# Hash marks by twelve rows of bits instead of a table of codes, and DMA transposes issued by another engine

### What does this kernel compute?

```python
q_bits = (einsum('bhsd,dk->bhsk', q, proj) > 0)      # 6 bits for each token
k_bits = (einsum('bhsd,dk->bhsk', k, proj) > 0)
mask = q_bucket[..., :, None] == k_bucket[..., None, :]   # the 6 bits as a number
scores = where(mask, scale * q @ k.T, -1e9)
attn = softmax(scores); x = attn @ v                 # 16 heads, 768 tokens, 64 wide
# x as 1536 x 512
h = x @ w_in;  x = (h * tanh(softplus(h))) @ w_out   # 512 -> 2048 -> 512, "first mixture"
h = x @ w_in2; s = h * softmax(h)                    # 512 -> 1024, "second mixture"
out = (layer_norm(s) * g_ln) @ w_out2                # -> 1536 x 512
```

### What does the change do?

- The code table and its matmuls go. The projection columns now hold each bit's sum twice for each side (`BITROWS` goes from 32 to 32 + 2 x 12 = 56), and one VectorE pass over the bits, `bits * factor[2] + factor[3]`, gives twelve rows of marks for each side of each half, so that a differing bit adds a huge positive number to the negated score. Two VectorE mark passes a head become one, the four mark DMAs carry 12 rows instead of 64, and the other mark rows are zeroed once.
- q is multiplied by -SCALE on GpSimd: one more pass over 128 x 768 a head, in front of the two that split q and k.
- VectorE's row pass writes the (negated, capped) scores to SBUF (`held`, float32, in place of `junk`, bfloat16) while it takes their minimum. ScalarE's exponential reads `held`. TensorE refills a score bank after VectorE's pass (`s_max`) instead of after the exponential (`s_exp`), and VectorE's pass waits for the exponential two tiles back.
- The first head is made in another order: two banks of bit sums, two passes for bits, four for marks, all parts by engines and none by DMA.
- SyncE issues both DMA transposes of the second mixture, between them its output stores.

```diff
-    nc.vector.tensor_scalar(marks[:, HALF * half:HALF * half + HALF], pm[:, 0:HALF],
-                            -EPS, None, ALU.max).then_inc(s_mk, 1)
+    nc.vector.tensor_scalar(marks[0:BITROWS], bits[0:BITROWS], factor[2][0:BITROWS],
+                            factor[3][0:BITROWS], ALU.mult, ALU.add).then_inc(s_mk, 1)
...
-def code_sums(i, half):
-    nc.tensor.matmul(code_bank(i, half), codes_sb[:, half, :], bits[:],
-                     start=True, stop=True).then_inc(s_code, 1)
...
     dve.wait_ge(s_sc, n + 1)
-    upto(s_max, dve, n - 1)
-    nc.vector.tensor_scalar(junk[:, j % 2], ps[j % 2][:, :, 0:HALF], -SCALE, None, ALU.mult,
-                            ALU.min, accum_out=nmax[:, j % 2:j % 2 + 1]).then_inc(s_max, 1)
+    upto(s_exp, dve, n - 1)
+    nc.vector.tensor_scalar(held[:, j % 2].rearrange("p (a n) -> p a n", a=2), ps[j % 2][:, :, 0:HALF],
+                            FLOOR, None, ALU.min, ALU.min,
+                            accum_out=nmax[:, j % 2:j % 2 + 1]).then_inc(s_max, 1)
...
-                         ps[jj % 2][:, :, 0:HALF], ACT.Exp, bias=nmax[:, jj % 2:jj % 2 + 1],
-                         scale=SCALE, accum_out=rowsum[:, jj // QT, jj % QT, 0:1]).then_inc(s_exp, 1)
+                         held[:, jj % 2].rearrange("p (a n) -> p a n", a=2), ACT.Exp,
+                         bias=nmax[:, jj % 2:jj % 2 + 1], scale=-1.0,
+                         accum_out=rowsum[:, jj // QT, jj % QT, 0:1]).then_inc(s_exp, 1)
...
-    upto(s_exp, pe, n - 1)
+    upto(s_max, pe, n - 1)
...
+    nc.gpsimd.tensor_scalar(qk_raw[:, s], qk_raw[:, s], factor[0], None, ALU.mult).then_inc(s_scaled, 1)
+    pool.wait_ge(s_scaled, i)
     nc.gpsimd.tensor_copy(qk_hi[:, s], qk_raw[:, s]).then_inc(s_hi, 1)
...
     for to, row in ((q_lm, MARKS * half), (k_hm, 32 + MARKS * half)):
         sp.dma_start(to[DH:DH + MARKS, s, cols].bitcast(F32),
                      marks[row:row + MARKS].bitcast(F32)).then_inc(s_md, 16)
...
-                    for e in (1, 0):                      # ScalarE
-                        act.wait_ge(s_plane[e], t + 1)
-                        upto(s_word[e], act, 2 * t)
-                        act.dma_start(turned(e)..., plane(e), transpose=True).then_inc(s_turn[e], 16)
...
+                    for e in (1, 0):                      # SyncE, with the stores between
+                        sp.wait_ge(s_plane[e], t + 1)
+                        upto(s_word[e], sp, 2 * t)
+                        sp.dma_start(turned(e)..., plane(e), transpose=True).then_inc(s_turn[e], 16)
```

More of the change, by code:

```diff
@@ L43 @@
 SCALE = float(DH) ** -0.5
-A, EPS = float(2 ** 120), float(2.0 ** -40)
-BITROWS = 32
+BIG, FLOOR = float(2.0 ** 80), float(2.0 ** 79)
+MARKS = 2 * NBITS
+BITROWS = 32 + 2 * MARKS
 FIRST_PAD = 96
@@ L112, in build @@
         s_lo0 = sem("first_qk_lo_half")
+        s_scaled = sem("pool_qk_scaled")
         s_hi = sem("qk_hi_ready")
@@ L158, in build @@
             qk_lo = sb(att, "qk_lo", [P, 2, SEQ], F32R)
-            marks = sb(att, "marks", [P, SEQ], F32R)
-            bits = sb(att, "bits", [P, HALF], F32R)
+            marks = sb(att, "marks", [P, HALF], F32R)
+            bits = sb(att, "bits", [P, HALF], F32)
             p_both = sb(att, "p_both", [P, 2, P], F32R)
@@ L174, in build @@
             pt_lo = sb(att, "pt_lo", [P, 2, QT, 2, P], F32R)
-            junk = sb(att, "junk", [P, 2, 2, HALF], BF16)
+            held = sb(att, "held", [P, 2, SEQ], F32)
             proj_raw = sb(att, "proj_raw", [P, 2, BITROWS], F32)
+            factors_sb = sb(att, "factors_sb", [P, 4], F32)
             nmax = sb(att, "nmax", [P, 2], F32)
@@ L190, in build @@
             LOAD = 16
+            factor = [factors_sb[:, k:k + 1] for k in range(4)]
             PLACED_HI, PLACED_LO, MARKED = 4 * 16, 2 * 16, 4 * 16
@@ L462, in place_hi, with place_marks @@
                         sp.dma_start(to.bitcast(F32), qk_hi[DH:P, s].bitcast(F32)).then_inc(s_dh[s], 16)
-                def place_marks(i, s, half):
+                def place_marks(i, s):
                     if not exists(i, NHEAD):
                         return
-                    sp.wait_ge(s_mk, 2 * i + half + 1)
+                    sp.wait_ge(s_mk, i)
                     upto(s_sc, sp, QT * (i - 1))
[L469 to L472, removed]
+                    for half in range(2):
+                        cols = slice(HALF * half, HALF * half + HALF)
+                        for to, row in ((q_lm, MARKS * half), (k_hm, 32 + MARKS * half)):
+                            sp.dma_start(to[DH:DH + MARKS, s, cols].bitcast(F32),
+                                         marks[row:row + MARKS].bitcast(F32)).then_inc(s_md, 16)
                 def spread_inverse(i, h):
@@ L531, in body @@
                         load_qk(i + 4, h)
[L532 removed]
+                        place_marks(i + 2, h)
                 for t in range(NPAIR):
@@ L572, in split_qk @@
                         upto(s_dh[s], pool, PLACED_HI * (head - 1 + s))
-                        pool.wait_ge(s_dl[s], PLACED_LO * head)
+                        upto(s_dl[s], pool, PLACED_LO * (head - 1 + s))
+                    nc.gpsimd.tensor_scalar(qk_raw[:, s], qk_raw[:, s], factor[0], None, ALU.mult).then_inc(s_scaled, 1)
+                    pool.wait_ge(s_scaled, i)
                     nc.gpsimd.tensor_copy(qk_hi[:, s], qk_raw[:, s]).then_inc(s_hi, 1)
@@ L699, in _ @@
                 act.wait_ge(c_proj, 16)
+                act.wait_ge(c_first, 16)
                 act.wait_ge(c_zero, 4)
-                nc.scalar.activation(p_both[:, :, 0:BITROWS], proj_raw[:], ACT.Copy).then_inc(c_phi, 1)
-                nc.scalar.activation(p_up[:, :, 0:BITROWS], proj_raw[:], ACT.Copy).then_inc(c_phi, 1)
+                for to in (p_both, p_up):
+                    nc.scalar.activation(to[:, :, 0:BITROWS], proj_raw[:], ACT.Copy, scale=factor[1]).then_inc(c_phi, 1)
                 for half, ready in enumerate((s_hi0, s_hi)):
@@ L711, in _ @@
                 nc.scalar.activation(q_hh[0:DH, 0], qk_hi[0:DH, 0], ACT.Copy).then_inc(s_first_a, 1)
-                nc.scalar.activation(k_hl[0:DH, 0], qk_hi[DH:P, 0], ACT.Copy).then_inc(s_first_a, 1)
[L713 to L717, removed]
+                act.wait_ge(s_bits0, 1)
+                nc.scalar.activation(minus_lo[:], bit_bank(0, 0)[DH:DH + BITROWS], ACT.Copy,
+                                     scale=-1.0).then_inc(s_neg0, 1)
+                act.wait_ge(s_bits, 1)
+                nc.scalar.activation(minus_lo_2, bit_bank(0, 1)[DH:DH + BITROWS], ACT.Copy,
+                                     scale=-1.0).then_inc(s_neg, 1)
+                nc.scalar.activation(k_hl[0:DH, 0], qk_hi[DH:P, 0], ACT.Copy).then_inc(s_first_a, 1)
+                act.wait_ge(s_lo0, 1)
+                act.wait_ge(s_lo, 1)
+                nc.scalar.activation(k_hl[DH:P, 0], qk_lo[DH:P, 0], ACT.Copy).then_inc(s_first_a, 1)
                 exp(0, 0)
@@ L745, in _ @@
             def _(dve):
+                for to in (q_lm, k_hm):
+                    nc.vector.memset(to[DH:P].bitcast(F32), 0.0).then_inc(c_rows, 1)
+                dve.wait_ge(c_first, 16)
                 dve.wait_ge(c_phi, 1)
-                nc.vector.tensor_tensor(p_both[:, :, DH:DH + BITROWS], proj_raw[:], p_both[:, :, 0:BITROWS],
-                                        ALU.subtract).then_inc(c_plo, 1)
+                nc.vector.scalar_tensor_tensor(out=p_both[:, :, DH:DH + BITROWS], in0=proj_raw[:], scalar=factor[1],
+                                               in1=p_both[:, :, 0:BITROWS], op0=ALU.mult,
+                                               op1=ALU.subtract).then_inc(c_plo, 1)
                 for half, (hi, lo) in enumerate(((s_hi0, s_lo0), (s_hi, s_lo))):
@@ L759, in bit, with mark @@
                     dve.wait_ge(s_neg, i + 1)
-                    if isinstance(i, int) and i == 0:
-                        dve.wait_ge(c_one, 1)
+                    if isinstance(i, int) and i == 1:
+                        dve.wait_ge(s_mk0, 4)
+                    upto(s_mk, dve, i - 1)
                     nc.vector.tensor_tensor(bits[0:BITROWS], pm[0:BITROWS, 0:HALF], minus_lo[:],
                                             ALU.is_gt).then_inc(s_bit, 1)
-                def mark(i, half):
+                def mark(i):
                     if not exists(i, NHEAD):
                         return
-                    dve.wait_ge(s_code, 2 * i + half + 1)
-                    if half == 0:
-                        upto(s_md, dve, MARKED * (i - 1))
-                    nc.vector.tensor_scalar(marks[:, HALF * half:HALF * half + HALF], pm[:, 0:HALF],
-                                            -EPS, None, ALU.max).then_inc(s_mk, 1)
+                    dve.wait_ge(s_bit, i + 1)
+                    upto(s_md, dve, MARKED * (i - 1))
+                    nc.vector.tensor_scalar(marks[0:BITROWS], bits[0:BITROWS], factor[2][0:BITROWS],
```

(94 more changed lines are left out.)

55 lines of the change are left out of this document (24 added, 31 removed).

### Where does the old version spend its time?

The page is one execution under the profiler, slowest core; times in us unless marked ns, Lnnn a source line. Parts: engine busy times, 40 slices in busy tenths (PEclk is TensorE's granted clock), DMA queues, the critical chain, the costliest instruction groups (busy, mean ns, idle before and its releaser), DMA issues. The chain is left out here.

```text
span 631.0 us, 10527 instructions
## 1 busy us (share of the span) xinstructions
PE 622.6 (99%) x3396; PEld 539.8 (86%) x3396; DVE 453.8 (72%) x855; ACT 397.5 (63%) x733; POOL 190.9 (30%) x171
## 2 busy tenths in 40 slices
PE   8999999999999999999999999999999999999997
PEld 5899999999999988888888888888888878888886
DVE  4898989999889967976566555576666657475652
ACT  5898898888889966764454444565555345454452
POOL 6248668676867620000000000000000023232330
PEclk9999999999999999999999999999999999999999
DMA  7686999878687422330000000011110022323231
GB/s 216 184 211 174 225 238 215 207 201 209 176 228 180 96 60 64 110 103 18 0 1 0 1 1 2 18 50 51 51 49 19 1 67 68 84 68 84 66 83 51
DMA packets 51957, 61.97 MB, mean 98 GB/s; under 512 B 30032, under 2 KB 36432, under 8 KB 51920
## 3 DMA queue, kind: packets, MB, share of 16 engines
q1 hardware_dynamic: 28400, 55.58, 33.6%
q10 hardware_dynamic: 23520, 5.93, 4.1%
HBM read 25.40 MB, written 3.19 MB: 45 GB/s over the span
## 5 line engine op out<-in xcount | busy, mean ns | idle before, releaser
L780 DVE TENSOR_SCALAR_CACHE_REDUCE junk<-scores 128x768 bf16<-128x768 f32 x96 | 91.4, 953 | 18.5 <-PE scores L889 18.3
L786 DVE TENSOR_TENSOR pt_lo<-probs_t,pt_hi 128x512 fp32r<-128x512 f32 x144 | 95.9, 685 | 6.1 <-ACT pt_hi L687 4.5
L1031 ACT ACTIVATE u_sb<-h 128x512 f32<-128x512 f32 x48 | 28.7, 598 | 112.4 <-PE h L362 112.4
L1184 POOL TENSOR_TENSOR st<-st 128x1 f32<-128x1 f32 x12 | 10.7, 893 | 289.5 <-DVE st L1284 289.5
L671 ACT ACTIVATE probs<-scores,nmax 128x768 f32<-128x768 f32 x96 | 86.4, 900 | 8.0 <-DVE junk L780 7.2
L687 ACT ACTIVATE pt_hi<-probs_t 128x512 fp32r<-128x512 f32 x144 | 81.9, 598 | 13.8 <-PE probs_t L903 10.3
L903 PE MATMUL probs_t<-id_sb,probs 128*128 128x128 f32 x576 | 81.0, 274 | 0.7 <-DVE pt_lo L786 0.7
L927 PE MATMUL pv_out<-pt_hi,v_hl 128*128 128x256 f32 x288 | 79.0, 304 | 0.0
L903 PEld LDWEIGHTS probs_t<-id_sb,probs 128*128 128x128 f32 x576 | 67.8, 140 | 7.7 <-issue 1.2
L927 PE MATMUL pv_out<-pt_lo,v_hl 128*128 128x256 f32 x288 | 72.5, 281 | 0.0
L1109 DVE TENSOR_SCALAR u_sb<-u_sb 128x512 f32<-128x512 f32 x48 | 20.5, 427 | 66.1 <-ACT u_sb L1031 65.9
(11 more groups left out here) (134 smaller groups left out, 1502.2 us busy)
## 6 DMA issues: line engine op xcount, KB each, us to landing
w_raw<-in_w SPq DMA_DIRECT2D x16, 512.0 KB, 4.2
qk_raw<-in_qk_t SPq DMA_DIRECT2D x15, 384.0 KB, 5.7
q_hh<-qk_hi SPq DMA_DIRECT2D x30, 192.0 KB, 4.6
w_raw<-in_w SPq DMA_DIRECT2D x16, 256.0 KB, 2.6
v_raw<-in_v SPq DMA_DIRECT2D x16, 192.0 KB, 3.9
q_lm<-qk_lo SPq DMA_DIRECT2D x16, 192.0 KB, 4.9
k_hl<-qk_lo SPq DMA_DIRECT2D x16, 192.0 KB, 5.4
moved<-pv_sb SPq DMA_DIRECT2D x16, 192.0 KB, 3.7
```

The costliest lines, as they stand in the source:

```text
L780: nc.vector.tensor_scalar(junk[:, j % 2], ps[j % 2][:, :, 0:HALF], -SCALE, None, ALU.mult, ALU.min, accum_out=nmax[:, j % 2:j % 2 + 1]).th ...
L786: nc.vector.tensor_tensor(blocks(pt_lo, jj, g), bankful(jj, g), blocks(pt_hi, jj, g), ALU.subtract).then_inc(s_pl[b], 1)
```

### How fast was the old version?

| | |
|---|---|
| time, median of 3 | 632.85 us (632.81 to 633.2) |
| the profiled execution's own time, and its span | 632.77 us, span 631.0 us |
| busy share of the span: TensorE matmul, weight load | 99%, 86% |
| VectorE, ScalarE, GpSimd | 72%, 63%, 30% |
| TensorE's granted clock, mean | 1.00 |
| 100 to 200 us (attention), busy: PE, PEld, DVE, ACT, POOL | 100.00, 96.27, 91.98, 88.86, 74.54 us |
| 560 to 631 us (second mixture), busy: PE, PEld, DVE, ACT, POOL | 67.54, 54.98, 38.52, 31.98, 19.47 us |

### Faster or slower?

About level: a run takes 0.31% more time than it did.

The changed kernel took 635.10 us, the median of 17 executions (633.28 to 636.31); the kernel before, measured beside it, took 632.78 us (632.65 to 633.35). The ratio is 1.0031, 95% interval 1.0022 to 1.0039. It is slower by 2.3 us, where 5.6 us less was forecast, and its executions spread over 3.0 us where those of before lie within 0.7 us.

The account below looks back on a forecast made before the run. TensorE was taken to bound the kernel from start to end. From 632.85 us, 5.1 us for thirty removed matmuls and 0.5 us at the start came off, giving 627.2 us, range 625.3 to 630.0.

Parts of the forecast that it names:

- The step that TensorE's own list sets the time: In the steady heads only a shorter TensorE list saves time: thirty code matmuls at 0.17 us each, 5.1 us less.
- The term of 0.5 us gained at the start: At the start, waits for bits (0.7 us) and most of the exponential's (0.6 us) go, against added first-head work: 0.5 us gained.
- The claim that moving the transposes gives nothing: In the second mixture, ScalarE's 27.6 us of issuing go away, but TensorE hardly waited for ScalarE there: no gain.
- GpSimd's new pass, taken to be off the path: In each head, GpSimd's added pass takes 0.8 to 1.8 us, taken up by its 2.2 us idle before splitting v.
- The rival: slower because the scores go through SBUF, 641 us: In attention, `held` slows VectorE and ScalarE by 0.15 us on each of 96 tiles, about 641 us; chance of slower 0.06.

### Why was the prediction wrong?

The main cause, outright: the gain that carried the forecast was not there to be had, and two new costs stood against the small one that was. Taking the code products of the last fourteen heads alone out of the kernel before brought 0.6 us, not 4.8. Against it the changed kernel loses 3.3 us before its second head, and 2.0 us to passes of VectorE that wait for GpSimd, as keeping the bits in PSUM showed (633.12 us instead of 635.10). The moved transposes give part of it back: with them on ScalarE again the kernel took 637.39 us.

In the profiled executions these parts add up. Forecast were 5.1 us less for the shorter list, 0.5 us less at the start and nothing elsewhere. Measured were 1.4 us less from the second head to the last with the mark passes' waits out of the way (190.12 instead of 191.55 us, with the bits in PSUM), 1.8 us more by these waits, 3.3 us more at the start and 1.1 us less in the second mixture: 2.6 us more, where the span grew by 2.4. The 1.4 us are more than the code products alone brought; which of the other changes gave the rest was not tried.

**The step that TensorE's own list sets the time.** This step failed. The prediction read 99% busy, waits of 0.6 us and matmuls one behind the other as a TensorE that nothing holds back in the steady heads, and valued each removed matmul by the 0.17 us to the next start: 5.1 us for thirty. With the product left out of the kernel before, 0.6 us of 4.8 came. Each head runs in a ring: scores, VectorE's row pass, ScalarE's exponential, transposes, ScalarE's high part, VectorE's low part, and only then may TensorE fill that bank again. In two of a head's six tiles, the third and the sixth, TensorE is in the midst of its transposes when the low part is just ending; a shorter list makes it arrive earlier and wait. Its weight loads waited for the low part 18 times, 3.4 us in all, between 45 and 200 us, where it had been 6 times and 1.2 us. The distance from the first transpose to the product behind the six grew from 0.72 to 0.85 us in the third tile of a head and from 0.58 to 0.64 in the first, 2.5 us over that stretch of the 3.7 us that the missing matmuls would free. That the ring takes the time back is read from these waits; no run took the wait itself away, and the delay in the first tile is not a wait for the low part. It could have been read before: in the kernel before this distance was 0.65 us in the tile at 122.5 us (122.52 to 123.17) and 0.57 us in the one behind it, with VectorE busy for 92 and ScalarE for 89 of 100 us. Between 100 and 200 us weight loads were busy for 96.27 us before and 93.76 us without the code product, which shows the gap that matmul busy time (100.00 in both) hides.

The Trainium skill says in Perfetto Trace Analysis, Identifying the Most-Contended Engine, that matmul busy time is no good measure of how near TensorE is to its limit, since matmuls are pipelined, and that weight-load busy time is a better one. This trace agrees, with those two numbers.

**The term of 0.5 us gained at the start.** The new start loses 2.6 us at the first scores and 3.3 us at the second head. The forecast named the first head's four mark passes and did not price them. They took 3.2 us in a row, 0.47 to 0.91 us each, for 12 rows of 384 elements, while the pair of passes they replace took 1.0 us, on two engines at once. Taken row by row the work is a fifth (12 rows instead of 64), yet a pass that nothing held took 0.47 us with 12 rows and 0.43 us with 56: its time did not fall with the rows. About 1 us more came from what is ahead: the scale factors' load, and ScalarE's high part, which started at 4.64 instead of 3.84 us. Then TensorE, having waited 3.0 us, ran eight products at half its clock (a granted 0.51), 0.32 us apart; with more idle products in that wait they were 0.17 us apart and the second head began 1.3 us earlier, at 25.56 us. The second head's scores then waited 1.1 us for the DMA of their marks, where they had waited 0.3 us for a DMA before. How much of this start the end feels is not shown: the 1.3 us given back brought no time (635.71 us), nor did they with the bits in PSUM (632.76 against 633.12 us, intervals that overlap).

**What was not foreseen: VectorE's mark pass waits for GpSimd.** Before, it read PSUM and took 0.53 us whatever GpSimd did. Now it goes from SBUF to SBUF and takes 0.43 us alone, but up to 1.36 us beside a GpSimd pass. In four of the seven long cases it ended 0.2 us after a GpSimd pass with two inputs, in the other three 1.1 us after GpSimd's new multiplication had begun, in the midst of it. With the bits read from PSUM it took 0.63 us every time, and the kernel 2.0 us less. Without GpSimd's new pass the mark passes fell beside its two-input passes, took up to 2.28 us, and the kernel 639.63 us.

The Trainium skill states the rule in SBUF — State Buffer, Who interferes with whom: VectorE and GpSimd share a pair of SBUF ports as an exclusive lock, and a tensor_scalar of VectorE that doesn't also write an accumulator can run in a mode that takes it when its operands are in SBUF; the one that comes second waits for the other's whole instruction. The trace agrees for GpSimd's casts and two-input passes. It does not agree for GpSimd's multiplication by a column of factors: that pass took 2.2 us, and three mark passes that began just behind its start ended 1.1 us after it, halfway through. The same section of the Trainium skill says that an instruction with at most one SBUF input outside those modes doesn't contend, and the passes from PSUM, 0.626 to 0.660 us, agree.

**The claim that moving the transposes gives nothing.** The mechanism was seen (27.6 us of issuing ahead of the second mixture's exponential) and dismissed, since TensorE waited only 0.2 us for ScalarE. But the last tile's chain isn't hidden by another tile's products. With SyncE issuing it ran 9.0 instead of 10.37 us from tile to tile and caught up; the second mixture was 1.1 us shorter than before. In the changed kernel, issuing by ScalarE cost 2.3 us, of which 1.2 us in the profiled execution were one pair of issues that took 3.8 instead of 2.6 us.

**GpSimd's new pass, taken to be off the path.** It was forecast at 0.8 to 1.8 us and took 2.28 us. That it was taken up by GpSimd's idle time held in the changed kernel: no tile waits for its results there. But it was not off the path altogether, as three of the seven long mark passes were held by it.

**The rival: slower because the scores go through SBUF, 641 us.** The kernel did end slower, but for other reasons. The exponential takes 933 instead of 900 ns and the row pass the same 951; with the exponential from PSUM again the kernel took 635.08 us.

### What carries over to other kernels?

A matmul taken from a TensorE that is 99% busy need not be worth its time (here 0.6 of 4.8 us came): look first for a ring through other engines' buffers that closes just behind it, for tiles in which the distance between starts is a little above the usual, and for waits of the weight loads. An elementwise pass that moves from PSUM to SBUF may begin to wait for GpSimd, so look at what GpSimd does beside it; shifting GpSimd's work can move the loss, or make it larger, instead of removing it. The last tile of a pipeline has no partner to hide behind: work taken off its chain, such as DMA issues of 1.3 us each, can count even where no wait is seen in the steady part (1.1 us here).

### What was unexpected of the hardware?

- GpSimd's passes hold VectorE's in different ways. Casts and two-input passes held it to their end: the mark pass then ended 0.20 to 0.22 us after them (for one, GpSimd to 49.08 us, mark pass to 49.30). The multiplication by a column of factors, 2.2 to 2.3 us long, let it through on the way: in three kernels seven mark passes of steady heads began within 0.4 us behind its start, and all seven ended 1.1 us after its start (for one, GpSimd from 58.99 to 61.20 us, mark pass to 60.10); two that began 0.8 and 1.0 us behind it took the 0.43 us that the pass takes alone. In the first head one that began 1.65 us behind its start was held to its end. What GpSimd does in that pass to allow it was not tried.
- This multiplication took 2.28 us for 128x768 elements on GpSimd, more than a subtraction with two tensor inputs (1.84 us) and a cast (0.83 us) of the same size.
- Less work on GpSimd made the kernel 4.5 us slower (639.63 us): its remaining passes came to lie beside VectorE's mark passes, which took 1.01 us on average instead of 0.72.
